# Reading the moving operand of the feed-forward matmuls from the last token to the first

### Which function is being tuned?

```python
def _moe_ref(x, w_in, w_out):            # layer 1
    h = x @ w_in
    g = np.maximum(h, 0.0) + np.log1p(np.exp(-np.abs(h)))
    return (g @ w_out).astype(np.float32)

def _moe2_ref(x, w_in, w_out):           # layer 2
    h = x @ w_in
    relu6 = np.clip(h + 3.0, 0.0, 6.0)
    g = h * relu6 / 6.0
    return (g @ w_out).astype(np.float32)

def reference(**kwargs):
    ...
    attn_out = _attn_ref(**attn_kwargs)
    x = np.ascontiguousarray(attn_out.transpose(0, 2, 1, 3)).reshape(B * S, H * D)
    x = _moe_ref(x=x, **moe_kwargs)
    return _moe2_ref(x=x, **moe2_kwargs)
```

### What does the change do?

On TensorE alone the loop over token tiles is written out in Python, three bodies in place of one, and the slices of tokens are fixed numbers. The moving operands of all feed-forward matmuls, x in `to_hidden` and g in `to_model`, are given with step -1 along the tokens. The weights, the PSUM outputs, the waits and the other engines are as before. Within a tile the hidden PSUM bank, and g with it, then holds the tokens in reversed order, and the reversed reading of g brings the accumulators back into the first order.

```diff
             with pe.Fori(0, LAYERS) as layer:
-                with pe.Fori(0, NTB) as t:
+                for t in range(NTB):
                     it = layer * NTB + t
                     s0 = it * NF
                     pe.wait_ge(x_ready, t * (TB // C) + TB // C)
-                    tokens = bass.ds(t * TB, TB)
+                    tokens = slice(t * TB, (t + 1) * TB)
 
                     def to_hidden(f):
                         pe.wait_ge(w_ready, layer * NF + (f + 1))
                         pe.wait_ge(hidden_free, s0 + (f + 1))
                         for k in range(KC):
-                            mm = three_passes(hidden[f % 2], weights(f, k * P), (x_hi[:, k, tokens], x_lo[:, k, tokens]),
+                            mm = three_passes(hidden[f % 2], weights(f, k * P),
+                                              (x_hi[:, k, tokens][:, ::-1], x_lo[:, k, tokens][:, ::-1]),
                                               k == 0, k == KC - 1)
                         mm.then_inc(hidden_done, 1)
 
                     def to_model(f):
                         pe.wait_ge(g_ready, s0 + (f + 1))
-                        g = (g_hi[:, f % 2, :], g_lo[:, f % 2, :])
+                        g = (g_hi[:, f % 2, ::-1], g_lo[:, f % 2, ::-1])
```

### What does the profiler show before the change?

How to read it: one execution, slowest core, us unless ns; L and a number is a source line. 1 busy time by engine, 2 the same in 40 slices (tenths; PEclk the granted TensorE clock), 3 DMA queues, 4 the chain that set the end, 5 groups by cost and what they waited for, 6 DMA issues and landing times.

```text
span 597.7 us, 7999 instructions
## 1 busy us (share of the span) xinstructions
PE 584.8 (98%) x2864; PEld 480.1 (80%) x2864; DVE 259.3 (43%) x442; ACT 178.0 (30%) x259; POOL 23.1 (4%) x24
## 2 busy tenths in 40 slices
PE   7988999999999999999999999999999999999997
PEld 7977788888788888788888888888888888888886
DVE  3888655543423333555654633332433232433321
ACT  1112554542533332555454401100311110311112
POOL 2534000000000000000000000000000000000000
PEclk8989999999999999999999999999999999999999
DMA  8964232220000000032232000000100000100001
GB/s 299 337 223 180 71 120 93 105 71 0 0 0 0 0 0 0 1 105 86 90 105 90 15 1 0 0 0 0 70 0 0 0 0 0 70 0 0 0 0 70
DMA packets 11961, 32.89 MB, mean 55 GB/s; under 512 B 1456, under 2 KB 1456, under 8 KB 11952
## 3 DMA queue, kind: packets, MB, share of 16 engines
q1 hardware_dynamic: 11952, 32.78, 15.9%
HBM read 29.63 MB, written 3.15 MB: 55 GB/s over the span
## 4 chain that ended last, share of the span: by engine, by line
PE 91%; issue 2%; DVE 2%; DMA 2%; ACT 1%; POOL 1%; SPq 0%; DVEq 0%; POOLq 0%; ACTq 0%
PE psum L554 29%; PE psum L556 29%; PE psum L555 29%; PE psum L540 1%; DMA stage<-weights_in 1%; PE psum L520 1%; DVE state L429 1%; PE psum L530 1%; DMA table<-table_in 1%; PE psum L496 1%; DVE probs L406 1%; POOL q_dec L312 0%; ACT lin L358 0%; POOL k_dec L316 0%; DVE g L451 0%
## 5 line engine op out<-in xcount | busy, mean ns | idle before, releaser
L362 ACT ACTIVATE lin<-psum,three 128x512 f32<-128x512 f32 x48 | 33.2, 691 | 221.1 <-PE psum L556 220.9
L451 DVE SCALAR_TENSOR_TENSOR g<-psum,lin 128x512 f32<-128x512 f32 x48 | 33.2, 691 | 132.7 <-ACT lin L358 132.7
L455 DVE SCALAR_TENSOR_TENSOR g<-lin,psum 128x512 f32<-128x512 f32 x48 | 33.1, 689 | 114.9 <-ACT lin L362 114.9
L554 PE MATMUL psum<-x_hi,w_hi_a 128*128 x192 | 75.2, 391 | 1.1 <-issue 0.7
L554 PE MATMUL psum<-x_hi,w_hi_b 128*128 x192 | 75.9, 396 | 0.0
L555 PE MATMUL psum<-x_lo,w_hi_b 128*128 x192 | 75.9, 396 | 0.0
L554 PE MATMUL psum<-g_hi,w_hi_b 128*128 128x512 f32 x192 | 75.9, 396 | 0.0
L555 PE MATMUL psum<-g_lo,w_hi_b 128*128 128x512 f32 x192 | 75.9, 396 | 0.0
L556 PE MATMUL psum<-g_hi,w_lo_b 128*128 128x512 f32 x192 | 75.9, 395 | 0.0
L556 PE MATMUL psum<-x_hi,w_lo_b 128*128 x192 | 75.9, 395 | 0.0
L556 PE MATMUL psum<-g_hi,w_lo_a 128*128 128x512 f32 x192 | 74.8, 390 | 0.0
(11 more groups left out here) (45 smaller groups left out, 676.0 us busy)
## 6 DMA issues: line engine op xcount, KB each, us to landing
stage<-weights_in SPq DMA_DIRECT2D x32, 512.0 KB, 3.3
qk<-qk_in SPq DMA_DIRECT2D x24, 256.0 KB, 5.0
kv<-kv_in SPq DMA_DIRECT2D x10, 512.0 KB, 5.8
out_t<-stage SPq DMA_DIRECT2D x12, 256.0 KB, 2.2
table<-table_in SPq DMA_DIRECT2D x1, 512.0 KB, 6.5
kv<-kv_in SPq DMA_DIRECT2D x2, 256.0 KB, 4.1
table<-table_in SPq DMA_DIRECT2D x1, 256.0 KB, 6.8
table<-table_in SPq DMA_DIRECT2D x1, 6.0 KB, 3.9
```

Source lines behind the costliest of these rows:

```text
L362: act.activation(lin[:, buf, :], hidden[buf], ACT.Relu, bias=three[:, 0:1]).then_inc(lin_ready, 1)
L451: dve.scalar_tensor_tensor(out=g32[:, buf, :], in0=hidden[buf], scalar=0.0, in1=lin[:, buf, :], op0=ALU.max, op1=ALU.add).then_inc(hidden_ ...
L455: dve.scalar_tensor_tensor(out=g32[:, buf, :], in0=lin[:, buf, :], scalar=6.0, in1=hidden[buf], op0=ALU.min, op1=ALU.mult).then_inc(hidden ...
L554: pe.matmul(to, w[0], x[0], start=start, stop=False)
```

### How fast was the old version?

| | |
|---|---|
| time, median of 3 runs | 599.47 us |
| profiled execution: its own time | 599.48 us |
| its span in the profile | 597.7 us |
| mean granted TensorE clock | 0.994 of full speed |
| TensorE matmuls busy | 584.8 us (98%), 2864 |
| TensorE weight loads busy | 480.1 us (80%), 2864 |
| VectorE busy | 259.3 us (43%) |
| ScalarE busy | 178.0 us (30%) |
| GpSimd busy | 23.1 us (4%) |
| chain that ended last | TensorE 91%: lines 554, 555 and 556 with 29% each |

### What was predicted before the run?

The prediction took TensorE to bound the kernel in the feed-forward layers. It summed 0 from the matmuls and about -0.3 us from the loop, and forecast 599.3 us, between 594 and 618.

### Did it help?

Slower: a run takes 1.1% more time than it did.

| | before | after |
|---|---|---|
| time, median of 6 runs each | 599.73 us | 606.14 us (604.85 to 607.97) |
| ratio after to before | | 1.0108, 95% interval 1.0083 to 1.0133 |
| profiled execution: own time, span | 599.48, 597.7 us | 607.57, 605.8 us |
| mean granted TensorE clock | 0.994 | 0.992 |

The kernel is slower by 1.1%. TensorE is as full as before: these are the stretches of the earlier trace rows in the trace after, with the same columns. The same 10 us of busy time at a granted clock of 1.00 hold 45 matmuls where they held 46.

What follows compares the result with a forecast made beforehand.

Steps and rivals of the forecast that it cites:

- The bound: Feed-forward layers, 62.7 us to the end of the 597.7 us span: TensorE busy throughout, 188 ns weight loads fitting beneath.
- Only the order is moved, so the matmuls add 0: Feed-forward matmuls: only the fetch order of 512 moving columns changes; count, bytes, weights, PSUM targets, waits stay; 0 us.
- this path: Moving operand's read: descending addresses may be served slower; 5 ns more in 2304 matmuls, 11.5 us, 611 us; slower 0.32.
- The sign that was seen and not used: Feed-forward matmul spacings differ by 8 ns with equal work, so addresses cost time; another order might spare some.
- The loop: TensorE's token loop: unrolling removes at most four branches and register addresses; -0.3 us or so.

### Why the prediction of no change was wrong

**The main cause.** Reading the moving operand downward puts the feed-forward matmuls 233.3 ns apart, at a full granted clock, with the same weight loads and no new wait. Upward they are 226.7 ns apart if weights and moving operand start at the same remainder by 512 bytes, which in the kernel before was so for half of the weights; the other half, 64 bytes off, stood at 233.3 ns already. So the 1152 matmuls of the cheap half paid: from 227.2 ns in their mean (226.7 where they run steadily) to 233.3, 6.1 ns each, 7.0 us. The trace shows 7.2 us more between the first and the last feed-forward matmul, and the time rose from 599.73 to 606.14 us. With the order put back and the loop left written out, the kernel took 599.32 us. With only x read downward it took 604.84 us, x's first-half matmuls 233 ns apart and g's 228. With all weights moved so that they start at the remainder of x and g, every matmul was cheap and the order cost its full price: 591.11 us upward, 607.2 us downward.

**The bound: right.** TensorE was said to bound the layers, with weight loads hidden beneath. It did. With two of three passes 384 columns wide, the narrow matmuls came 172 to 181 ns apart, less than a weight load of 188 ns takes, and the time fell to 517.35 us. A price on every matmul therefore lands on the end undiluted.

**"Only the order is moved, so the matmuls add 0": the step that failed.** Count, bytes and waits did stay, but the matmul's spacing also hangs on the order in which its moving operand is read. The term should have been +7 us. The prediction named this path with an assumed 5 ns on 2304 matmuls, 611 us; the size per matmul was near (6.1 ns in the mean), but only half as many paid, so that the 11.5 us of this path is over the 7 measured. It gave too little weight to it: slower had 0.32, no change 0.53. The range of 594 to 618 us held the measured 606.14 us.

**The sign that was seen and not used.** Matmuls of equal work start closer together with the first half of the weights than with the second, and the prediction took this as "something about addresses costs time". That was the case: with 448 unused bytes ahead of the second-half weights, both halves came to 226.7 ns and the kernel took 591.11 us. If a spacing moves with addresses while nothing else differs, a new order of addresses is not likely to be neutral, and for matmuls that already run at the lowest level seen a rise is the likelier way. That the dear half would not pay again could not be told from this. The small spacing was also read as 225 ns and the difference as 8; the rows, 0.68 and 0.70 us for three, give 226.7 and 6.7.

**The loop: right.** About -0.3 us had been put down for the branches saved. With the loop written out alone the ratio was 1.0004 (0.9992 to 1.0017): nothing that shows, although TensorE's code was brought in with 22 transfers in place of 5.

**Two rules by which the order is free.** The Trainium skill, page "SBUF — State Buffer", section "Specifications (TRN2)", says that SBUF has lines of 16 bytes, that at least two hits in a line are needed for full bandwidth, and that each cross to a new line pays a penalty. By that rule a downward read with step -1 would cost no more than an upward one, since it makes as many hits in each line and as many crossings. The traces disagree for TensorE's moving read beside weight loads: 233.3 against 226.7 ns. The Trainium skill, page "TensorE: Matmul & The Clock Gate", section "Back-to-back issue gap", gives N / 2.4 + 2.5 ns for the isolated gap, 216 ns for 512 columns, whatever the order and the offsets, and about 131 ns for a matmul of 512 columns in a sustained stream of weight loads and matmuls. The rows here, which are such a stream in float32r, show 226.7 ns at best and 236.4 at worst: 11 to 20 ns above the formula, varying with addresses, and nowhere near 131.

**What stays open.** That the offset between the two starts matters, and that moving both together does not, suggests that the reads of the weights and of the moving operand, which overlap in time, get in each other's way in SBUF, and that a downward read can't keep out of it. This is only argued; no run here shows the two reads apart, and a downward read that costs the same wherever the tiles lie, and that adds nothing where their offset already costs as much, fits the full reversal as well. No run reads the weights downward. With x and g 64 bytes higher against the weights, the downward spacing stayed at 233.3 ns. Whether the price is per matmul or per column is open too, and so is which feature of a downward read costs: with only the third pass of each product downward the rise in the mean was 1.8 of 3.0 ns and not a third.

### What carries over to other kernels?

Keep the moving operand of a stream of matmuls ascending and contiguous; if a reversal is wanted, make it where an engine has time to spare. Look in the trace for groups of equal matmuls with unequal durations: here 389 against 396 ns pointed at 1152 x 6.6 ns, 7.6 us, and 448 unused bytes of SBUF gave back 8.7 (599.83 to 591.11 us), by starting the weights at the same remainder by 512 bytes as the moving tiles. When TensorE bounds and a change touches how its operands lie or are walked, do not book it as zero: a step of 6.6 ns in 2304 matmuls is 15 us.

### What did the runs show of the hardware that was not expected?

- Spacing of 512-column float32r matmuls, each with its own weight load, at a granted clock of 1.00: 226.7 ns upward when weights and moving operand start at the same remainder by 512 bytes; 233.3 ns with the weights 64 bytes off and 232.4 ns with them 128 bytes off; 230.4 ns with the four tiles of x and g at 64, 192, 320 and 448 bytes past the weights' remainder; 236.3 ns with these tiles at other unequal remainders, each 4 bytes past a multiple of 128.
- Downward: 233.3 ns at equal remainders and at 64 bytes off; 236.4 ns with the tiles of the last case.
- In blocks of 128 bytes from last to first 232.4 ns, blocks from first to last with each read from its end 235.6 ns; an upward read in such blocks was not run.
- The effect of the offset repeats after 512 bytes: with 448 unused bytes the second-half weights start at 156288, 139776 bytes (273 x 512, which is no multiple of 1024) above the first-half ones at 16512, and were as cheap. At 128 bytes off they were dear, so it does not repeat after 128.
- The change of level is not sharp: in the kernel before, groups of twelve first-half matmuls right behind second-half ones come to 229 ns in the mean; at the start of a tile, where a second first-half group follows, that one is at 226.7 again.
